# Scores of the fourth and fifth tile moved ahead of the first unit's products

**Profiler page.** The page is one execution under the profiler, slowest core; times in us unless marked ns, Lnnn a source line. Parts: engine busy times, 40 slices in busy tenths (PEclk is TensorE's granted clock), DMA queues, the critical chain, the costliest instruction groups (busy, mean ns, idle before and its releaser), DMA issues.

```text
span 1162.5 us, 18724 instructions
## 1 busy us (share of the span) xinstructions
PE 1156.6 (99%) x7595; PEld 1127.7 (97%) x7595; DVE 860.9 (74%) x1154; ACT 495.7 (43%) x837; POOL 0.7 (0%) x6
## 2 busy tenths in 40 slices
PE   8999999999999999999999999999999999999999
PEld 8999998989999999999999999999999999999999
DVE  6786789788788893367887878697346787777778
ACT  6555464445445542245433333344233533333334
POOL 0000000000000000000000000000000000000000
PEclk9999999999999999999999999999999999999999
DMA  7396794879878989938786877748894877676762
GB/s 274 139 347 241 292 351 179 345 279 379 327 298 306 366 331 347 337 133 331 299 289 231 318 257 269 254 167 282 253 362 167 330 264 266 253 266 252 266 253 91
DMA packets 73593, 319.53 MB, mean 275 GB/s; under 512 B 7388, under 2 KB 14500, under 8 KB 57124
## 3 DMA queue, kind: packets, MB, share of 16 engines
q1 hardware_dynamic: 72932, 317.17, 73.9%
q10 hardware_dynamic: 576, 1.18, 0.3%
HBM read 221.81 MB, written 96.51 MB: 274 GB/s over the span
## 4 chain that ended last, share of the span: by engine, by line
PE 99%; DVE 0%; ACT 0%; issue 0%; ACTq 0%
PE ps L713 22%; PE ps L714 22%; PE ps L715 21%; PE ps L1151 20%; PE ps L1059 11%; PE ps L741 1%; PE ps L722 1%; PE ps L730 1%; PE ps L768 0%; PE ps L797 0%; PE ps L833 0%; ACT early L1287 0%; DVE early L1965 0%; DVE rowmax L1913 0%; ACT x L1278 0%
## 5 line engine op out<-in xcount | busy, mean ns | idle before, releaser
L1151 PE MATMUL ps<-hw,w2s 128*128 128x384 f32 x1320 | 231.4, 334 | 0.0
L1151 PEld LDWEIGHTS ps<-hw,w2s 128*128 128x128 f32 x1320 | 229.0, 188 | 0.0
L1278 ACT ACTIVATE ps<-ps 128x384 f32<-128x384 f32 (+1 forms) x185 | 92.1, 503 | 195.8 <-PE ps L715 185.7
L713 PE MATMUL ps<-x,wab 128*128 128x384 f32 x500 | 167.5, 335 | 0.0
L715 PE MATMUL ps<-x,wab 128*128 128x384 f32 x500 | 167.1, 334 | 0.0
L714 PE MATMUL ps<-x,wab 128*128 128x384 f32 x500 | 167.1, 334 | 0.0
L1278 ACT ACTIVATE hw<-xraw 128x768 fp32r<-128x768 f32 x112 | 94.6, 846 | 163.7 <-DVE xraw L2420 86.9
L713 PE MATMUL ps<-x,w1s 128*128 128x384 f32 x448 | 150.3, 335 | 0.0
L715 PE MATMUL ps<-x,w1s 128*128 128x384 f32 x448 | 149.7, 334 | 0.0
L714 PE MATMUL ps<-x,w1s 128*128 128x384 f32 x448 | 149.7, 334 | 0.0
L1059 PE MATMUL ps<-w,h 128*128 128x512 f32 x576 | 133.0, 391 | 0.0
(11 more groups left out here) (212 smaller groups left out, 1779.6 us busy)
## 6 DMA issues: line engine op xcount, KB each, us to landing
wab<-kept_ab SPq DMA_DIRECT2D x70, 512.0 KB, 5.8
w1s<-kept_w SPq DMA_DIRECT2D x32, 1024.0 KB, 6.3
w2s<-kept_w SPq DMA_DIRECT2D x16, 2048.0 KB, 7.4
w1s<-kept_w SPq DMA_DIRECT2D x16, 1536.0 KB, 6.1
w2s<-kept_w SPq DMA_DIRECT2D x16, 1536.0 KB, 6.3
kept_ab<-wab SPq DMA_DIRECT2D x42, 512.0 KB, 4.9
raw<-in_w SPq DMA_DIRECT2D x16, 1024.0 KB, 10.1
kept_w<-w SPq DMA_DIRECT2D x16, 1024.0 KB, 12.8
```

Source lines behind the costliest of these rows:

```text
L713: pe.matmul(dst, stat(HI), mov(HI), start=first, stop=False, skip_group_check=True)
L1151: return pe.matmul(ps[:, first_bank + s, 0:N], w2s[:, n, w_part, at:at + P], hw[:, H_PLACE[n], h_part, kt, :], start=begins, stop=ends, sk ...
L1278: return act.activation(dst, src, ACT.Copy)
```

**Starting point.**

| what | value |
|---|---|
| time, median of 3 (lowest to highest) | 1164.54 us (1163.71 to 1165.87) |
| span of the profiled execution | 1162.5 us |
| TensorE matmul busy | 1156.6 us (99%) |
| VectorE busy | 860.9 us (74%) |
| ScalarE busy | 495.7 us (43%) |
| chain that ended last | PE 99% |
| TensorE clock granted | 9 or more tenths in every slice |

**Task.**

```python
scores = scale * np.matmul(q_c, k_c.transpose(0, 1, 2, 4, 3))
scores = scores - np.max(scores, axis=-1, keepdims=True)
attn = np.exp(scores)
attn = attn / (np.sum(attn, axis=-1, keepdims=True) + 1e-09)
out = np.matmul(attn, v_c)
...
a = x @ w_a
b = x @ w_b
return (a * b @ w_out).astype(np.float32)
...
for e in range(E):
    h = np.maximum(x @ w1[e], 0.0)
    out += p[:, e:e + 1] * (h @ w2[e])
```

**Modification.** The scores of the fourth tile (number 3) go into the fillers ahead of the first transpose, 32 fillers ahead of them and 4 behind, into the upper half of banks 4 and 5. Its queries and keys are loaded right behind those of the third tile, the keys from ScalarE's queue. The fifth tile's scores go ahead of the first unit, into banks 6 and 7. The third tile's attention is put into banks 2 and 3 alone, the second unit into banks 2 and 3, and the fourth tile's transpose into bank 4. ScalarE and VectorE read from the new places, in a changed order.

```diff
--- before.py
+++ after.py
@@ -280,7 +280,7 @@
         kept_wo = nc.dram_tensor("kept_wo", [7, 3, P, 2, 2, 256], F32, kind="Internal").ap()
         kept_p = nc.dram_tensor("kept_p", [NT * E, P], F32, kind="Internal").ap()
         BA, BE, BC, BB = (0, 1), (2, 3), (4, 5), (6, 7)
-        UNIT_BANKS = ((0, 1), (6, 7), (0, 1), (6, 7), (4, 5), (6, 7), (4, 5), (6, 7))
+        UNIT_BANKS = ((0, 1), (2, 3), (0, 1), (6, 7), (4, 5), (6, 7), (4, 5), (6, 7))
 
         qk_in = [sem(f"qk_in{n}") for n in range(8)]
         v_in = [sem(f"v_in{n}") for n in range(8)]
@@ -480,14 +480,13 @@
             def load_w2(w):
                 sp.dma_start(raw[:, 1, :], w2_in[w, :, :]).then_inc(raw_in[1], 16)
 
-            for t in range(3):
+            for t in range(4):
                 load_q(t)
             load_v(0)
             load_a(0)
             load_v(1)
             load_b(0)
             load_v(2)
-            load_qk(3)
             load_qk(4)
             load_ab(1)
             load_qk(5)
@@ -772,7 +771,7 @@
 
                 if step == 0:
                     pe.wait_ge(ab_hi, 2)
-                    pe.wait_ge(half_way, 5)
+                    pe.wait_ge(half_way, 4)
                     for m in range(2):
                         for kt in (0, 2):
                             term(m, kt, HI, HI)
@@ -1213,7 +1212,10 @@
             score(1, 4)
             keep_warm(8)
             score(2, 6)
-            keep_warm(36)
+            keep_warm(32)
+            pe.wait_ge(exp_done, 2)
+            score(3, 4, 256)
+            keep_warm(4)
             pe.wait_ge(ident_set, 1)
             turn_p(0, 0)
             keep_warm(14)
@@ -1227,22 +1229,21 @@
             attend(1, 4)
             pe.wait_ge(v_in[qk_slot(2)], 16)
             pe.wait_ge(half_way, 3)
-            attend_half(0, 6, 0).then_inc(half_way, 1)
+
+            pe.wait_ge(ab_hi, 1)
+            attend_half(0, 2, 256)
             pe.wait_ge(pT_set, 3)
-
-            pe.wait_ge(ab_hi, 1)
-            attend_half(1, 2, 256).then_inc(attended, 1)
+            attend_half(1, 2, 384).then_inc(attended, 1)
+            score(4, 6)
             first_unit(0)
             first_unit(1)
-            pe.wait_ge(xf_set, 1)
-            score(3, 4)
-            score(4, 4, 256)
             first_unit(2)
             make_unit(1)
-            turn_p(3, 2)
+            turn_p(3, 4)
             make_unit(2, (0,))
             pe.wait_ge(a_saved, 2)
             pe.wait_ge(g_plain, 2)
+            pe.wait_ge(exp_done, 5)
             score(5, 6)
             attend(3, 2)
             turn_p(4, 4)
@@ -1282,7 +1283,7 @@
                 act.activation(slot_p(t), slot_p(t), ACT.Exp, scale=SCALE).then_inc(exp_done, 1)
 
             def exp_heads(t, bank, at=0):
-                act.wait_ge(neg_set, 5 if t == 3 else t + 1)
+                act.wait_ge(neg_set, t + 1)
                 for hd in range(HEADS):
                     last = act.activation(slot_p(t)[:, hd * BLK:(hd + 1) * BLK],
                                           ps[:, bank + hd // 4, at + hd % 4 * BLK:at + (hd % 4 + 1) * BLK], ACT.Exp,
@@ -1313,9 +1314,6 @@
 
             def round_x_half(m, bank, column):
                 return copy(x[:, XA11:XA11 + 2, HI, m, 2 * P:3 * P], half_features(bank, column))
-
-            def save_x_half(m, bank, column):
-                return copy(xf(0)[:, 1:4:2, m, 2 * P:3 * P], half_features(bank, column))
 
             def save_x(t, bank, column=0):
 
@@ -1805,26 +1803,22 @@
             act.wait_ge(p_turned, 3)
             save_pT_half(1, 1).then_inc(pT_set, 1)
             round_x(1, 4)
-            act.wait_ge(half_way, 4)
-            round_x_half(0, 6, 0).then_inc(half_way, 1)
             act.wait_ge(attended, 3)
-            round_x_half(1, 2, 256).then_inc(x_hi, 1)
+            round_x_half(0, 2, 256).then_inc(half_way, 1)
+            round_x_half(1, 2, 384).then_inc(x_hi, 1)
             act.wait_ge(ab_hi, 2)
             round_ab(0, 0, 2)
             round_ab(0, 0, 3)
             save_x(1, 4)
-            act.wait_ge(x_lo, 2)
-            save_x_half(1, 2, 256)
+            save_x(2, 2, 256)
             save_x(0, 2)
-            act.wait_ge(x_lo, 3)
-            save_x_half(0, 6, 0).then_inc(xf_set, 1)
+            exp_heads(3, 4, 256)
+            save_a(0)
             round_ab(0, 1, 0)
             round_ab(0, 1, 1)
-            save_a(0)
-            exp_heads(3, 4)
-            exp_heads(4, 4, 256)
+            exp_heads(4, 6)
             save_a(1)
-            save_pT(3, 2)
+            save_pT(3, 4)
             round_ab(0, 1, 2)
             save_a(2)
             round_ab(0, 1, 3)
@@ -2602,19 +2596,19 @@
             low_ab(0, 0, 0)
             low_ab(0, 0, 1)
             low_x(1, 4)
-            dve.wait_ge(half_way, 5)
-            low_x_half(1, 2, 256)
+            dve.wait_ge(half_way, 4)
             low_x(0, 2)
-            low_x_half(0, 6, 0).then_inc(x_lo, 1)
+            low_x_half(0, 2, 256)
+            low_x_half(1, 2, 384).then_inc(x_lo, 1)
+            dve.wait_ge(xf_set, 1)
+            negate_max(3, 4, 256)
             low_ab(0, 0, 2)
             low_ab(0, 0, 3)
-            dve.wait_ge(scored, 5)
-            negate_max(3, 4)
-            negate_max(4, 4, 256)
+            negate_max(4, 6)
+            normalise(3)
             unit_g(0)
             low_ab(0, 1, 0)
             low_ab(0, 1, 1)
-            normalise(3)
             unit_g(1)
             normalise(4)
             low_ab(0, 1, 2)
```

**After the run.** The edit hardly moved the run time (+0.3%).

The changed kernel takes 1167.81 us (median; 1167.68 to 1168.54), the kernel before 1164.54 us (1163.71 to 1165.87), each over five executions. The ratio is 1.003, with a 95% interval of 1.0019 to 1.0041: slower by 0.3%, or 3.3 us, where 1.3 us of gain were forecast.

What follows compares the result with a forecast made beforehand. TensorE, busy 1156.6 of 1162.5 us, was taken to set the time. Taking 1.67 us of scores out of its stream, less a 0.27 us later start, gains 1.3 to 1.4 us: 1163.2 us, range 1162.4 to 1164.2.

Steps and rivals of the forecast that it cites:

- The sum of TensorE's stream: Around the first unit: two tiles' scores removed, 1.67 us, against a 0.27 us later start; gain 1.3 to 1.4 us.
- the first unit's first two parts: First unit on TensorE: its first two parts take 3.3 us from their start, so the third starts at about 19.7 us.
- which the units behind it keep: their waits move along with them: Units after the first: they keep the whole 1.3 to 1.4 us gain, as their waits shift with them.
- The loads: Half a megabyte more ahead of first values and weights delays those about 1.3 us at 400 GB/s, still in time.
- The other side: Late weights or third tile's values stall TensorE some 3 us and more, about 1167.5 us; slower by over 0.2%: 0.06.

**Why the prediction was wrong.**

The main cause: the changed kernel runs TensorE out of instructions. It stands for 3.17 us in the midst of the fifth tile's scores, until a packet of 16 KB of instructions has come that waited behind loads of data; and the engine's clock falls to half on top, for 6.8 us in the profiled execution. With nothing changed but the 100 fillers (products of zeros that nothing reads), replaced by 28 wider ones so that the packet's end falls elsewhere, the same kernel took 1163.05 us in place of 1167.81 us.

- **The sum of TensorE's stream was right.** The prediction put the gain at 1.3 to 1.4 us: the scores fill idle time ahead of the first turn and ahead of the first unit, and leave the stretch behind it. With the stop out of the way the changed kernel took 1163.05 us against 1164.39 us for the kernel before, timed beside it, 1.34 us less (the 95% interval allows 0.2 to 2.3 us; against the kernel before with the same wide fillers, 1164.12 us, it is 1.07 us), and the forecast had been 1163.2 us. In the profiled executions the second unit begins 1.40 us sooner (21.12 and 22.52 us). One figure on the way was off: the first unit's first two parts were given 3.3 us, while its start at 16.65 and its third part at 19.7 us go with the 3.04 us of the profile before. Nothing in the sum hangs on it.

- **The step that failed: "which the units behind it keep: their waits move along with them", with the first unit at 16.65 us.** The first unit began at 20.22 us. The sum knew waits for engines and for data and took for granted that an instruction is there when its turn comes: it put the supply of instructions at nothing. From one end to the next stand 126 products with their weight loads (222 to 348); over the whole program 7595 products go with 60 packets. Before, the packet in question lasted 6.3 us, from about 13.7 to 20.02 us, since it held 16 long products of the first unit (3 us) and the idle 0.59 us; the next packet came nearly in time, and the stop was 0.27 us. In the changed kernel the fourth tile's 32 score products stand ahead of this packet, so it begins earlier in the stream and ends before the first unit: in place of the 16 long products and 28 of the scores it holds 12 scores and 32 other short products. The engine used it up in 4.15 us (12.07 to 16.22 us), and the next came 7.31 us after 12.07 us. The time taken out of the stream was, unseen, time that the fetch needed.

- **The loads: right for the data, wrong by what it left out.** The prediction asked whether half a megabyte more makes values and weights late, and said no; the trace has no wait for them. Its 400 GB/s is near what the queues of the kernel before moved (397 GB/s from 4 to 8 us, 408 from 12 to 16 us). It did not ask what else stands in that line. With 2.3 MB of later loads held back until the fifth tile's scores were done (issued from 17.4 us), the instruction packet moved in the half microsecond from 14.0 in place of 17.0 us, the stop shrank from 3.17 to 0.55 us, and the kernel took 1163.55 us. A weaker hold, of 1.3 MB until 14.9 us, left a stop of 2.12 us and 1167.3 us.

- **The clock was not in the sum.** In the profiled execution, from the end of the stop at 19.38 us to the second unit at 26.71 us there are 20 score products and the first unit's 24. At full clock the scores take 0.4 us (32 take 0.63) and the 24 products 4.29 us (16.83 to 21.12 us, with the wide fillers), so 7.33 us less 4.69 us, 2.6 us, are the half clock's. That idle time alone is enough for it was shown with the kernel before, made to wait 2.97 us ahead of the first unit with its instructions at hand: the clock fell to half for 3.4 us, which cost 1.6 us beside the later start, and that kernel took 1167.81 us (1164.32 us without the wait).

- **The account.** In the two profiled executions the changed kernel's span is 5.6 us above that with wide fillers (1166.7 and 1161.1 us). From the start of the fifth tile's scores to the second unit it takes 10.94 us against 4.92 us: 3.2 us of stop, 2.6 us of clock, and 0.2 us in which the last product ahead of the stop runs out alone. Of these 6.0 us it wins back 0.4 us, since its scores begin sooner (15.77 and 16.20 us). That profiled execution is the slowest of its five (1168.54 us); by the medians the loss is 4.76 us (1167.81 less 1163.05 us). With the 1.34 us gained by the moves that is 3.4 us slower, and 3.3 us were measured. Part of the difference of about 0.8 us may be the clock: the mean granted clock is 0.997 in the profiled execution, with its 6.8 us at half, but 0.999 in three of the other four, much as in the kernel made to wait (0.998 to 0.999) with its 3.4 us at half. The fourth has 0.997 and took 1167.91 us all the same, so how stop and clock share the loss there stays open.

- **The other side, as forecast:** a time of about 1167.5 us if TensorE stood some 3 us and more behind the third tile's turn. Size, place and time were nearly those measured; the cause given, late weights or values, was not the one, so that this number came out is luck.

- **The sign was in the profile of before.** The 0.27 us of idle time in the midst of two tiles' scores, ended by "issue", stands where no semaphore is waited for. It was counted as a gap to be won; it was the end of a packet, already late. With the same kernel's fillers made wide the scores ran through without it.

What stays open: what sets how long the packet waits in line. It came sooner the less data was queued, but 2.3 MB fewer brought 3 us, where the 389 GB/s that the queues moved while the engine stood would make it 5.9 us, so it didn't wait behind all of them. And when a packet is asked for, no trace shows: in these traces the next transfer started 1.1 to 4.9 us after TensorE had gone on from such a stop.

**What to carry to other kernels.**

A stop that the profile ascribes to "issue", in the midst of a run of equal instructions, was here each time the end of an instruction packet. Where you meet one, count the instructions from the start of the program to it, and see what a change does to that count and to the time between two such ends. Where short instructions are packed closely while the DMA queues are full, try fewer and wider ones, or loads held back until they are needed: here wide fillers gave 1163.05 us, 0.11% under the kernel before (clear of no difference only just, the interval ends at 0.9998), and with loads held too 1163.02 us. Where one packet's end moves, look at the others too: the same wide fillers in the kernel before took its stop of 0.27 us away and left it open to one of 1.61 us. And ask what else used the idle time that is to be filled: the moves here gained 1.34 us with the stop out of the way, and lost 3.3 us with it.

**What the runs showed of the hardware that was not expected.**

- An instruction packet of 16 KB, once its transfer begins, still takes 2.3 to 2.7 us until TensorE goes on, in every such stop between 10 and 21 us of these traces: in the changed kernel from 17.0 to 19.38 us; with 2.3 MB of loads held back from 14.3 to 16.80 us; in the kernel before from 17.8 to 20.29 us. With the 1.2 us from the end of a stop to the next transfer where few data flow (19.38 to 20.5 us in the changed kernel), that makes, as an estimate which takes a packet to be asked for only then, some 3.5 us a packet at the least, close to the 4.15 us in which the changed kernel used one up.
- The times of the two kernels spread differently, and no run shows why. The kernel before, with its stop of 0.27 us, lies between 1163.37 and 1165.61 us; the changed kernel with wide fillers between 1162.71 and 1163.18 us.
- Nearly equal idle stretches brought half clock of different length: 3.17 us in the changed kernel 6.8 us of it, 2.97 us in the kernel made to wait 3.4 us. Shorter ones brought 3.4 us as well: 2.38 us with only the first fillers wide, 2.12 us with the weaker hold, 1.61 us in the kernel before with wide fillers. An idle 0.55 us, with 2.3 MB held back, left the clock full (1.000). In the changed kernel the clock fell while the engine still stood, in the four others only after it had gone on. In the rows wholly at half the granted clock reads 0.50 of full in each of them.
